# Attention scores in one-pass matmuls: q and k split into two parts each, and loaded apart from v

### Which function is being tuned?

```python
B, H, S, D = 4, 8, 576, 64
scores = np.matmul(q, k.transpose(0, 1, 3, 2)) / np.sqrt(D)
scores = scores + bias[None]                      # bias: (H, S, S)
scores = scores - np.max(scores, axis=-1, keepdims=True)
attn = np.exp(scores)
attn = attn / (np.sum(attn, axis=-1, keepdims=True) + 1e-09)
out = np.matmul(attn, v)
...
```

### What does the change do?

q and k of a unit are written as a high part, rounded to fp32r by a copy on ScalarE, and a low part, the rest, by a subtraction on GpSimd in four pieces. The scores are then three fp32r matmuls for each head and half (high·high, low·high, high·low) that add up in PSUM, instead of one f32 matmul. The parts have two buffers each, in memory that the later layers use. The transfer of a unit is cut into one for k and q and one for v. ScalarE and GpSimd make the parts of a unit inside their loops over the tiles of the units before; those of unit 0 stand ahead of its first scores.

```diff
+        self.QK = S + FULL * P + P
     def load(self, sp, u):
-        sp.dma_start(self.qkv[i][:], self.qkv_dram[u // self.B, u % self.B]).then_inc(self.loaded[i], 16)
+        sp.dma_start(self.qkv[i][:, 0:self.QK], self.qkv_dram[u // self.B, u % self.B, :, 0:self.QK]).then_inc(self.loaded[i], 16)
+    def load_v(self, sp, u):
+        sp.dma_start(self.qkv[i][:, self.QK:], self.qkv_dram[u // self.B, u % self.B, :, self.QK:]).then_inc(self.v_loaded[i], 16)
...
         @block.sync
             for u in range(UNITS):
+                if u and u + 2 < UNITS:
+                    sp.wait_ge(scored, 2 * TILES * u)
+                    given.load(sp, u + 2)
...
                 if u and u + 2 < UNITS:
                     sp.wait_ge(summed, 2 * u)
-                    given.load(sp, u + 2)
+                    given.load_v(sp, u + 2)
...
         @block.gpsimd
+            def qk_low(u, n):
+                own = slice(n * QK // 4, (n + 1) * QK // 4)
+                if n == 0:
+                    pool.wait_ge(qk_hi_done, u + 1)
+                    wait(pool, scored, 2 * TILES * (u - 1))
+                nc.gpsimd.tensor_tensor(qk_lo[u % 2][:, own], given.qkv[u % given.LOADS][:, own],
+                                        qk_hi[u % 2][:, own].bitcast(F32), ALU.subtract).then_inc(qk_lo_done, 1)
...
+            for n in range(4):
+                qk_low(0, n)
             add_eps(0, 0)
             norm(0, 0)
             add_eps(0, 1)
             for u in range(UNITS):
                 for i in range(TILES):
                     if later(u, i, 1):
                         norm(*later(u, i, 1))
                     if later(u, i, 2):
                         add_eps(*later(u, i, 2))
+                    if u == 0 and i < 2:
+                        qk_low(1, 2 * i)
+                        qk_low(1, 2 * i + 1)
+                    if u + 2 < UNITS and i == TILES - 1:
+                        qk_low(u + 2, 0)
+                        qk_low(u + 2, 1)
+                    if 1 <= u < LAST and i < 2:
+                        qk_low(u + 1, 2 + i)
...
         @block.scalar
+            def qk_high(u):
+                act.wait_ge(loaded[u % given.LOADS], 16 * (u // given.LOADS + 1))
+                wait(act, scored, 2 * TILES * (u - 1))
+                nc.scalar.copy(qk_hi[u % 2][:], given.qkv[u % given.LOADS][:, 0:QK]).then_inc(qk_hi_done, 1)
+
+            qk_high(0)
+            qk_high(1)
             exps(0, 0)
...
                     take_lower(u, i)
+                    if u + 2 < UNITS and i == 3:
+                        qk_high(u + 2)
...
         @block.tensor
             def scores(u, i):
                 if i == 0:
-                    pe.wait_ge(loaded[e], 16 * (u // given.LOADS + 1))
+                    pe.wait_ge(qk_lo_done, 4 * u + 4)
                 wait(pe, biased, count_biased(u, i, 0) - 1)
                 for half in range(2):
-                    for a in range(2):
-                        last = nc.tensor.matmul(score[a][:, half, 0:HALF], queries, k[e][rows, cols], start=True, stop=True)
-                        if half:
-                            last.then_inc(scored, 1)
+                    for n, (q, k) in enumerate(((hi, hi), (lo, hi), (hi, lo))):
+                        for a in range(2):
+                            last = nc.tensor.matmul(score[a][:, half, 0:HALF], q[rows, at:at + P], k[rows, HALF * half:HALF * half + HALF],
+                                                    start=(n == 0), stop=(n == 2))
+                            if half and n == 2:
+                                last.then_inc(scored, 1)
             def product(u, half, k0, k1):
+                if k0 == 0 and half == 0:
+                    pe.wait_ge(given.v_loaded[e], 16 * (u // given.LOADS + 1))
```

More of the change, by code:

```diff
@@ L275, in __init__ @@
         self.bias_stored = [sem(f"bias_stored{i}") for i in range(carried.OUTS)]
+        self.QK = S + FULL * P + P
         self.loaded = [sem(f"loaded{i}") for i in range(self.LOADS)]
+        self.v_loaded = [sem(f"v_loaded{i}") for i in range(self.LOADS)]
         self.bias_loaded = [sem(f"bias_loaded{t}") for t in range(self.TILES)]
@@ L281, in load @@
         i = u % self.LOADS
-        sp.dma_start(self.qkv[i][:], self.qkv_dram[u // self.B, u % self.B]).then_inc(self.loaded[i], 16)
+        sp.dma_start(self.qkv[i][:, 0:self.QK], self.qkv_dram[u // self.B, u % self.B, :, 0:self.QK]).then_inc(self.loaded[i], 16)
+    def load_v(self, sp, u):
+        i = u % self.LOADS
+        sp.dma_start(self.qkv[i][:, self.QK:], self.qkv_dram[u // self.B, u % self.B, :, self.QK:]).then_inc(self.v_loaded[i], 16)
     def load_bias(self, sp, pair, i):
@@ L300, in sync @@
             self.load(sp, u)
+            self.load_v(sp, u)
     def last_bias(self, sp, tiles):
@@ L328, in attention @@
         sb, ps, sem = space.sb, space.ps, space.sem
-        ident, bias, k, q, q_rem, v = given.ident, given.bias, given.k, given.q, given.q_rem, given.v
+        ident, bias, v, QK = given.ident, given.bias, given.v, given.QK
         loaded, bias_loaded = given.loaded, given.bias_loaded
@@ L342, in attention @@
         outp = ps("out", [P, 512])
+        qk_hi = [given.carried.place(f"at_qk_hi{i}", [P, QK], given.carried.acts_at[0] + i * QK, F32R) for i in range(2)]
+        qk_lo = [given.carried.place(f"at_qk_lo{i}", [P, QK], given.carried.acts_at[0] + (2 + i) * QK, F32R) for i in range(2)]
+        EDGE = S + FULL * P
+        qk_hi_done = sem("qk_hi_done")
+        qk_lo_done = sem("qk_lo_done")
         padded = sem("padded")
@@ L578, in scores @@
             def scores(u, i):
-                e = u % given.LOADS
                 if i == 0:
-                    pe.wait_ge(loaded[e], 16 * (u // given.LOADS + 1))
+                    pe.wait_ge(qk_lo_done, 4 * u + 4)
                 wait(pe, biased, count_biased(u, i, 0) - 1)
+                hi, lo = qk_hi[u % 2], qk_lo[u % 2]
+                at = EDGE if i == 0 else S + P * (i - 1)
                 for half in range(2):
-                    cols = slice(HALF * half, HALF * half + HALF)
-                    for a in range(2):
-                        rows = slice(D * a, D * a + D)
-                        queries = q_rem[e][rows] if i == 0 else q[e][rows, P * (i - 1):P * i]
-                        last = nc.tensor.matmul(score[a][:, half, 0:HALF], queries, k[e][rows, cols], start=True, stop=True)
-                        if half:
-                            last.then_inc(scored, 1)
+                    for n, (q, k) in enumerate(((hi, hi), (lo, hi), (hi, lo))):
+                        for a in range(2):
+                            rows = slice(D * a, D * a + D)
+                            last = nc.tensor.matmul(score[a][:, half, 0:HALF], q[rows, at:at + P], k[rows, HALF * half:HALF * half + HALF],
+                                                    start=(n == 0), stop=(n == 2))
+                            if half and n == 2:
+                                last.then_inc(scored, 1)
             def product(u, half, k0, k1):
                 e = u % given.LOADS
+                if k0 == 0 and half == 0:
+                    pe.wait_ge(given.v_loaded[e], 16 * (u // given.LOADS + 1))
                 if k0 == 0:
```

### What does the profiler show before the change?

How to read it: one execution, slowest core, us unless ns; L and a number is a source line. 1 busy time by engine, 2 the same in 40 slices (tenths; PEclk the granted TensorE clock), 3 DMA queues, 4 the chain that set the end, 5 groups by cost and what they waited for, 6 DMA issues and landing times.

```text
span 1093.7 us, 19624 instructions
## 1 busy us (share of the span) xinstructions
PE 990.3 (91%) x7702; PEld 850.4 (78%) x7702; DVE 725.3 (66%) x1602; ACT 426.0 (39%) x881; POOL 204.8 (19%) x322
## 2 busy tenths in 40 slices
PE   5658999999963589999998997999999999899998
PEld 2126666666643589999998997999999999788887
DVE  7946777777757669788784656768778687812210
ACT  6745776776652211111113554242322313422210
POOL 0014455455546021111101001121111210000000
PEclk9967999999996789999998998999999999999999
DMA  6840644525233001203043321223121222743321
GB/s 222 251 147 1 182 139 120 163 73 167 90 86 139 1 20 63 83 20 106 1 156 107 98 66 44 81 90 107 43 96 74 61 87 85 272 144 108 133 86 39
DMA packets 79819, 110.80 MB, mean 101 GB/s; under 512 B 8816, under 2 KB 50416, under 8 KB 79728
## 3 DMA queue, kind: packets, MB, share of 16 engines
q1 hardware_dynamic: 79728, 109.56, 30.8%
HBM read 67.97 MB, written 41.56 MB: 100 GB/s over the span
## 4 chain that ended last, share of the span: by engine, by line
PE 61%; DVE 6%; issue 1%; ACT 1%; DVEq 0%
PE mlp_bank L1225 40%; PE mlp_bank L1263 14%; PE mlp_bank L1245 7%; DVE t_lo L955 2%; DVE u_lo L950 1%; ACT u_hi L1089 1%; DVE u_r L999 1%; DVE u_r L974 0%; ACT t_hi L1095 0%; DVE u_v L983 0%; DVE u_u L980 0%; DVE t_sums L807 0%; DVE t_sums L805 0%; DVE t_sums L804 0%; DVE dn_l L1012 0%
## 5 line engine op out<-in xcount | busy, mean ns | idle before, releaser
L1225 PE MATMUL mlp_bank<-t_hi,u_hi 128*128 128x288 f32 x1176 | 355.2, 302 | 48.2 <-DVE u_lo L950 23.2
L1225 PE MATMUL mlp_bank<-t_hi,u_lo 128*128 128x288 f32 x1176 | 352.4, 300 | 0.0
L1225 PE MATMUL mlp_bank<-t_lo,u_hi 128*128 128x288 f32 x1176 | 351.3, 299 | 0.0
L1225 PEld LDWEIGHTS mlp_bank<-t_hi,u_hi 128*128 128x128 f32 x1176 | 226.1, 192 | 52.0 <-DVE u_lo L950 23.9
L1225 PEld LDWEIGHTS mlp_bank<-t_lo,u_hi 128*128 128x128 f32 x1176 | 226.7, 193 | 0.0
L1225 PEld LDWEIGHTS mlp_bank<-t_hi,u_lo 128*128 128x128 f32 x1176 | 226.3, 192 | 0.0
L1102 ACT COPY u_p<-mlp_bank 128x288 f32<-128x288 f32 x84 | 33.3, 396 | 299.3 <-PE mlp_bank L1225 299.3
L459 DVE CUSTOM_DVE_ANT_0 at_prob<-at_score,ai_bias 128x576 f32<-128x576 f32 x128 | 91.9, 755 | 49.6 <-PE at_score L588 49.6
L588 PE MATMUL at_score<-ai_qkv 64*128 64x288 f32 x640 | 106.6, 454 | 19.9 <-DVE at_low L459 14.6
L588 PEld LDWEIGHTS at_score<-ai_qkv 64*128 64x128 f32 x640 | 59.9, 198 | 66.7 <-DVE at_low L459 45.5
L435 POOL TENSOR_SCALAR at_prob<-at_prob,at_rinv 128x576 f32<-128x576 f32 x128 | 93.9, 746 | 93.2 <-DVE at_rinv L469 93.2
(11 more groups left out here) (98 smaller groups left out, 1610.7 us busy)
## 6 DMA issues: line engine op xcount, KB each, us to landing
ai_qkv<-in_qkv SPq DMA_DIRECT2D x16, 928.0 KB, 5.3
scratch_g<-u_r SPq DMA_DIRECT2D x24, 576.0 KB, 2.8
g_raw<-scratch_g SPq DMA_DIRECT2D x9, 1536.0 KB, 6.7
scratch_bias<-bias_out SPq DMA_DIRECT2D x36, 295.5 KB, 3.3
scratch_h<-u_r SPq DMA_DIRECT2D x12, 576.0 KB, 2.9
h_raw<-scratch_h SPq DMA_DIRECT2D x8, 864.0 KB, 4.6
ai_bias<-scratch_bias SPq DMA_DIRECT2D x16, 288.0 KB, 4.0
u_raw<-in_moe_w SPq DMA_DIRECT2D x36, 128.0 KB, 3.0
```

Of the source, the lines that this page charges most:

```text
L1225: last = nc.tensor.matmul(to, w[:, which, kt], t[c][:, which, kt], start=(kt == 0 and s == 0), stop=(kt == 1 and s == 2))
```

### What were the times without the change?

| | |
|---|---|
| time, median of 3 | 1095.3 us (1094.45 to 1099.84) |
| the profiled execution | 1095.52 us, its span in the trace 1093.7 us |
| TensorE matmul busy | 990.3 us (91%) |
| VectorE, ScalarE, GpSimd busy | 725.3 us (66%), 426.0 us (39%), 204.8 us (19%) |
| score matmuls, line 588 | 106.6 us in 640 records |
| products with v, line 604 | 94.8 us in 640 records |
| first score matmul of the attention | at 67.0 us |
| last product of the attention | at 322.1 us |

### What did the forecast say?

The prediction took TensorE to bound the attention: 21 us saved on scores, less 5 for waiting on pieces and 4 at the start, gives 12 us less, 1083.5 us; it predicted 1084 us, range 1074 to 1096.

### Did it help?

New time over old: 1.0106, so slower.

| | before | changed |
|---|---|---|
| median, of 4 runs each | 1097.24 us (1094.45 to 1099.84) | 1109.09 us (1104.82 to 1112.35) |
| ratio, with its 95% interval | | 1.0106 (1.0057 to 1.0155) |
| profiled execution, span in its trace | 1095.52, 1093.7 us | 1107.37, 1105.6 us |
| first scores start | 67.02 us | 71.43 us |
| last tile's scores start | 307.90 us | 319.69 us |

The kernel became slower by about 1.1%. In the traces all of it lies in the attention: the layers behind it take the same time.

A forecast was written before the change was run, and what follows sets the result against it.

The forecast's parts named there:

- TensorE sets the pace, so shorter scores come off the end: Attention: TensorE busy 57.83 of 60 us, so time off the scores shortens the kernel unless a helper becomes the limit.
- 0.26 us saved a tile, 21 us in all: Attention scores on TensorE: 0.82 us a tile instead of 1.08, over 80 tiles, saves 21 us.
- ScalarE's copy fits: ScalarE in attention: a 1.2 us copy raises its load from 10.5 to 11.7 us in a unit of some 14.
- GpSimd's pieces cost about 0.3 us of waiting a unit, 5 us: GpSimd in attention: four pieces of 0.88 us fit on average; the last, behind a normalisation, costs 5 us of waiting.
- The start costs 4 us net: Attention's start: first scores wait 4.7 us for copy and four pieces; shorter low-clock scores give about 1 us back.
- Slower subtraction beside VectorE, as the way to the other side: GpSimd in attention: pieces of 1.3 us and more make it the limit, ending at 1102 us; slower kernel chance 0.14.

The follow-up runs named there:

- a kernel with the same work in better places: Changed kernel with the copy in tile 2 and pieces between norm and sum in tiles 3, 3, 4, 0: 1089.49 us, ratio 0.9953.
- the mended kernel: Changed kernel with copy in tile 2, pieces in tiles 3, 3, 4, 0, first tile's scores f32, weight transfers in units 4 and 5: 1083.11 us, ratio 0.9889.

### Why was the prediction wrong?

The forecast was 1084 us (1074 to 1096), faster; measured were 1109.09 against 1097.24 us, slower by 1.1%.

The attention works in 16 units (a pair of heads each) of five tiles of query rows. The main cause: GpSimd makes the low part of q and k in four pieces, and in 13 units running the last comes 1.4 us after TensorE is ready for the scores that need it (in one more it comes 0.5 us late). The trace counts 19.1 us of such waiting. Set against a kernel with the same work in better places (13.90 us a unit), the changed kernel takes 15.31 us, 1.41 more.

Point by point:

- **TensorE sets the pace, so shorter scores come off the end.** Right. With the one-pass matmuls and without the new work of ScalarE and GpSimd, a unit fell from 14.78 to 13.91 us, and TensorE was busy 57.8 of 60 us.
- **0.26 us saved a tile, 21 us in all.** The right mechanism, but this term was too large. A tile's scores take 0.90 us, not 0.82 (1.08 before), so 0.18 a tile and 14 us. I had halved the pitch read at the low clock, 0.24 us, to 0.12; at the full clock it is 0.13 us, and the first pair takes 0.24. Beside this, the Trainium skill, in "TensorE: Matmul & The Clock Gate", section "Back-to-back issue gap", gives columns over 2.4 GHz plus 2.5 ns for an isolated matmul, 122.5 ns for 288 columns as an estimate by that page. The traces, with one weight load for each matmul, show more, 0.13 us, and that decides.
- **ScalarE's copy fits.** Right by itself: with the copy and without the pieces a unit took 13.91 us. In tile 3, where the change has it, however, it delays the next unit's exponentials, and with them GpSimd's sum; with the pieces in place that is 0.41 us a unit (15.31 to 14.90 us with the copy one tile sooner or left out).
- **GpSimd's pieces cost about 0.3 us of waiting a unit, 5 us.** This is the step that failed. The size of a piece was right (838 ns, 0.88 forecast) and so was the remark that the last one comes just before its scores. But I priced one tile by itself, and the wait is 1.4 us a unit, some 19 us in all. GpSimd has in three tiles running about 2.6 us to do (two pieces with a light tile, then twice a normalisation of 1.47, a sum of 0.19 and a piece of 0.84 us), while a tile lasts 2.7 to 2.9 us: it catches up almost nothing of a late start. The copy makes it start about 1 us late (before the first sum it waits 1.09 us for the exponentials, 0.15 with the copy one tile sooner), and for the 7.2 us up to the end of the last piece it never waits. That late start is only 0.41 of the 1.4 us: with the copy one tile sooner GpSimd even waited 0.50 us for VectorE within this run of work, and the last piece still came 1.0 us late, since two full tiles of its work, 5.3 us, stand between that wait and the scores. Its idle time lies in the other tiles. An average load (42 of 60 us) says nothing on this. Moving only the last piece one tile ahead brought the unit from 15.31 to 14.08 us.
- **The start costs 4 us net (4.7 for the copy and four pieces, 1 given back by shorter scores at the low clock).** Right in size: first scores 4.41 us later, 3.94 us behind at tile 10, and with the first tile left in f32 the attention ended 3.8 us sooner (4.3 with the helpers' work in better places). That the net came out is partly luck. The shorter tiles at the low clock gave back 2.9 us by tile 7 and not 1, and most of it was lost again as TensorE's clock rose 6 us later than before and tile 7 took 4.81 us against 2.88; neither was forecast.
- **Slower subtraction beside VectorE, as the way to the other side.** That mechanism, forecast as 1.3 us a piece, did not occur: a piece took 838 ns, and VectorE's pass over the scores 755 ns in both kernels. So the chance of 0.14 for a slower kernel covered the outcome for another reason. Its price does not add up either: over 1.2 us a unit beyond what the scores saved, in 14 units, and 4 us at the start would be some 21 us more than 1095.3, 1116 us and not 1102. Measured were 0.53 us a unit beyond what was saved (15.31 against 14.78 us).
- **Not foreseen:** one wait of 3.7 us for the first reload of the bias, behind weights and the new transfer in the queue; it lengthened that tile by 1.6 us (4.59 against 2.97 us). With the weights issued later it was gone.

The sum with the measured terms: -14.1 (16 units of 0.88 us) +19.1 +4.4 +1.6 = +11.0 us; in the traces the attention ends 11.6 us later, and the spans differ by 11.9. It takes every unit at its length at the full clock; what the low clock and its later rise did in the first tiles is not a term of it, and the 0.6 us that are missing are not assigned.

That the helpers and not the matmuls lost the time is shown from the other side too: with f32 scores and the same copy and pieces a unit took 15.64 us and the kernel 1111.95 us (before 1094.82). What stays open is how much the start and the reload are worth in the total taken singly: the traces give 3.8 and 2.3 us, the times do not resolve them. With places, start and queue all mended the kernel took 1083.11 us against 1093.46 (ratio 0.9889). That this is the gain of 12 us that the forecast had expected is a coincidence of terms: it had 21 us for the scores less 9 for pieces and start, where the scores give 14 us and the mended kernel pays almost nothing for either.

### What carries over to other kernels?

When work is moved to an engine with idle time, lay it tile by tile into that engine's own timeline and ask for each tile what the engine has to do, what it waits for, and when the result is due; a mean load well under one does not help if the idle time lies in other tiles. Put helper work into the gap between two steps that wait for others, and have it ready well ahead of its use (here 2.1 us, where a tile lasts 2.8): the same instructions took 1.41 us a unit or nothing. Read the pitch of an instruction at the clock at which it will run.

### What did the runs show of the hardware?

- The pitch of one-pass matmuls with 288 columns is 0.24 us at 1.2 GHz but 0.13 us at 2.4 GHz, the same for one of 128 rows with its weights and for a pair of 64 rows each. So two fp32r matmuls of 64 rows on different halves cost TensorE no more than one of 128 rows.
- Three one-pass products are only a little shorter than one f32 matmul: 0.90 against 1.08 us for a tile.
- GpSimd takes 838 ns for a subtraction of two inputs with 304 columns, 2.8 ns a column, but 748 ns for the normalisation of 576, 1.3 ns a column. The Trainium skill, in "GPSIMD Engine Reference", section "3.1 Elementwise — side-by-side cycle accounting", puts about 2.6 cycles an element on two-input work, because both inputs share a read port. By its 1.2 GHz that is 2.2 ns, an estimate by that page; the direction agrees, the measured figure is higher.
- TensorE's clock left the low level at different times in the attention's first tiles: at about 86 us with only the transfer cut, at 94 to 96 in the kernel before, whose matmuls are the same, and just before 102 in the changed kernel. At 1.2 GHz the first tiles last 3.9 to 4.0 us with f32 scores and mostly 3.5 with one-pass scores, at 2.4 GHz tiles last 2.9 to 3.1 and, where nothing holds them up, 2.7 to 2.9.
- The layers, untouched, took 767.3 to 773.0 us from trace to trace. In stretches of 50 us the mean granted clock behind the first 100 us did not fall under 0.97 in the trace of 767.3 us, and fell to 0.93 twice in that of 773.0. A gain of 2 us elsewhere is hidden by this.
